# A fused attention and two-MLP kernel: TensorE's chunk loop written out, the state update moved up, and the first gate product begun before the last third of x

## The diff under test

Four edits. TensorE's loop over chunks 2 to 4 becomes a Python loop, so that its code is written out three times with constants in place of register values. On VectorE `next_state` moves from slot 6, behind the three additions of `result_in_blocks(..., 1)`, to slot 5, behind the four multiplications of `result_in_blocks(..., 0)` and ahead of `feed_lo`. `up` can do a part of its three blocks of x. TensorE's `first_chunk` ends with the first two blocks of the gate product, then the transposes of kg (`open_chunk(1)`), then the third block; chunk 1 leaves these out of its first slot.

```diff
-            def up(m, f, part):
+            def up(m, f, part, blocks=range(KC)):
...
-                for c in range(KC):
+                for c in blocks:
                     if f == 0 and part == 0:
                         pe.wait_ge(xlo_ready, m * KC + c + 1)
...
-                last.then_inc((gate_done, val_done)[part], 1)
+                if blocks[-1] == KC - 1:
+                    last.then_inc((gate_done, val_done)[part], 1)
...
                 transpose_x(0, 2)
                 transpose_next(G, MISC)
-
-            def chunk(c, m, last=False):
+                up(0, 0, 0, range(KC - 1))
+                open_chunk(1)
+                up(0, 0, 0, (KC - 1,))
+
+            def chunk(c, m, begun=False, last=False):
                 pe.wait_ge(td_ready, c * G + 1)
                 for g in range(G):
-                    for slot in range(SLOTS):
+                    for slot in range(1 if begun and g == 0 else 0, SLOTS):
...
-            chunk(1, 0)
-            with pe.Fori(2, NC - 1) as c:
+            chunk(1, 0, begun=True)
+            for c in range(2, NC - 1):
                 chunk(c, c - 1)
...
                 elif slot == 5:
                     result_in_blocks(dve, tt, n, c, g, 0)
+                    next_state(n - 1, (g - 1) % G, VAL)
                     feed_lo(m, FPU * g + 1)
                 elif slot == 6:
                     result_in_blocks(dve, tt, n, c, g, 1)
-                    next_state(n - 1, (g - 1) % G, VAL)
                     near_weights(n)
```

## The program it belongs to

```python
for t in range(S):                                   # attention, S = 768
    cur = einsum('bhd,bhe->bhde', u * k[t], v[t])
    y[t] = einsum('bhd,bhde->bhe', r[t], state + cur)
    state = w[t][..., None] * state + einsum('bhd,bhe->bhde', k[t], v[t])
x = y reshaped to (3072, 384)
x = (sigmoid(x @ w_gate) * (x @ w_val)) @ moe_w_out  # first MLP
h = maximum(x @ w_in, 0)
out = (h * h) @ moe2_w_out                           # second MLP
```

## The kernel as it stood

| what | value |
|---|---|
| time, median of 3 runs | 1051.55 us |
| time of the profiled execution | 1050.08 us |
| its span | 1048.1 us |
| PE busy | 1028.3 us (98%), 10338 instructions |
| PEld busy | 891.2 us (85%) |
| DVE busy | 613.4 us (59%) |
| ACT busy | 518.2 us (49%) |
| mean granted clock of TensorE | 0.998 |

### Its profile

How to read it: one execution, slowest core, us unless ns; L and a number is a source line. 1 busy time by engine, 2 the same in 40 slices (tenths; PEclk the granted TensorE clock), 3 DMA queues, 4 the chain that set the end, 5 groups by cost and what they waited for, 6 DMA issues and landing times.

```text
span 1048.1 us, 25299 instructions
## 1 busy us (share of the span) xinstructions
PE 1028.3 (98%) x10338; PEld 891.2 (85%) x10338; DVE 613.4 (59%) x1605; ACT 518.2 (49%) x1213; POOL 24.5 (2%) x48
## 2 busy tenths in 40 slices
PE   7989999999999999999999999999999999999998
PEld 7878888888788878888888888899998999989898
DVE  7888886877687777768765445242433424234232
ACT  5867756656656565566665444232322323223232
POOL 2011110000000000000000000000000000000000
PEclk9999999999999999999999999999999999999999
DMA  6353212222121121112100801001001010010000
GB/s 186 104 138 100 69 28 60 54 49 50 55 54 45 40 67 44 40 40 69 40 17 2 296 6 39 23 1 61 1 1 61 1 61 1 0 60 0 30 0 30
DMA packets 65697, 52.92 MB, mean 50 GB/s; under 512 B 29232, under 2 KB 58032, under 8 KB 65584
## 3 DMA queue, kind: packets, MB, share of 16 engines
q1 hardware_dynamic: 65152, 51.04, 16.6%
q10 hardware_dynamic: 432, 0.30, 0.1%
HBM read 41.88 MB, written 9.44 MB: 49 GB/s over the span
## 4 chain that ended last, share of the span: by engine, by line
PE 85%; DVE 8%; ACT 4%; issue 2%; POOL 0%; DVEq 0%; POOLq 0%; ACTq 0%
PE psum L842 24%; PE psum L844 24%; PE psum L843 24%; PE psum L668 3%; PE psum L660 2%; PE psum L741 2%; PE psum L746 1%; ACT rz L1032 1%; PE psum L775 1%; PE psum L705 1%; DVE kd L1401 1%; PE psum L812 1%; DVE rd L1393 1%; PE psum L821 1%; DVE g_lo L1551 1%
## 5 line engine op out<-in xcount | busy, mean ns | idle before, releaser
L1007 ACT CAST g_hi<-g_full 128x512 fp32r<-128x512 f32 x120 | 74.5, 621 | 272.8 <-PE psum L844 194.0
L1551 DVE TENSOR_TENSOR g_lo<-g_full,g_hi 128x512 fp32r<-128x512 f32 x120 | 82.7, 689 | 213.0 <-ACT g_hi L1007 213.0
L842 PE MATMUL psum<-x_hi,w_hi 128*128 128x512 f32 x432 | 172.9, 400 | 2.6 <-DVE state L1456 2.6
L844 PE MATMUL psum<-x_hi,w_lo 128*128 128x512 f32 x432 | 168.5, 390 | 0.0
L843 PE MATMUL psum<-x_lo,w_hi 128*128 128x512 f32 x432 | 168.4, 390 | 0.0
L1032 ACT ACTIVATE rz<-rd,head_mask 96x256 f32<-96x256 f32 x220 | 100.2, 506 | 21.6 <-DVE rd L1393 20.6
L842 PEld LDWEIGHTS psum<-x_hi,w_hi 128*128 128x128 f32 x432 | 81.2, 188 | 21.3 <-DVE state L1456 5.1
L844 PEld LDWEIGHTS psum<-x_hi,w_lo 128*128 128x128 f32 x432 | 81.1, 188 | 17.5
L843 PEld LDWEIGHTS psum<-x_lo,w_hi 128*128 128x128 f32 x432 | 81.3, 188 | 15.3
L842 PE MATMUL psum<-g_hi,w_hi 128*128 128x512 f32 x216 | 84.5, 391 | 0.0
L844 PE MATMUL psum<-g_hi,w_lo 128*128 128x512 f32 x216 | 84.1, 389 | 0.0
(11 more groups left out here) (154 smaller groups left out, 2098.6 us busy)
## 6 DMA issues: line engine op xcount, KB each, us to landing
w_raw<-in_moe_w_out SPq DMA_DIRECT2D x7, 768.0 KB, 6.1
vt<-in_v SPq DMA_DIRECT2D x48, 96.0 KB, 2.5
vn<-in_v SPq DMA_DIRECT2D x48, 96.0 KB, 2.6
x_scratch<-x_out SPq DMA_DIRECT2D x18, 256.0 KB, 2.3
x_in<-x_scratch SPq DMA_DIRECT2D x6, 768.0 KB, 4.9
out_y<-o_sb SPq DMA_DIRECT2D x5, 768.0 KB, 4.0
rt<-in_r SPq DMA_DIRECT2D x39, 96.0 KB
kt<-in_k SPq DMA_DIRECT2D x39, 96.0 KB
```

What stands on the lines that cost most here:

```text
L842: mm(o, a_hi, b_hi, start=first, stop=False, skip_group_check=True)
L844: return mm(o, a_lo, b_hi, start=False, stop=last, skip_group_check=True)
L1007: return nc.scalar.copy(hi, src).then_inc(ready, 1)
L1551: return tt(lo, src, hi.bitcast(F32), SUB).then_inc(ready, 1)
```

## Timing with the edit

Faster: a run takes 0.84% less time than it did.

The kernel after the change takes 1042.09 us, the median of five runs (1041.63 to 1042.55), against 1051.55 us (1048.69 to 1052.01) before on the same chip. The ratio is 0.9916 with a 95% interval of 0.9903 to 0.9930: faster by 0.84%.

The account below looks back on a forecast made before the run. TensorE was taken to bound the kernel, busy for 1028.3 of 1048.1 us, so only its gaps could be won. Loop 3.9, state 3.5 and first gate product 0.8 summed to 8.2 us: 1043.5 us, range 1040 to 1048.

Parts of the forecast that it names:

- the loop's jumps: TensorE's loop over chunks 2 to 4: two jumps back vanish when written out, winning 3.9 us.
- the wait for the state: TensorE's six waits for VectorE's state instructions should vanish, some 4.1 us, put at 3.5 us after a deduction for VectorE.
- the first gate product: TensorE before chunk 1: six matmuls fill the wait for the totals, winning 0.8 us.
- six losses of 0.7 us: TensorE's six state waits: starts 0.92 us apart where 0.23 is usual, some 4.1 us in all.
- nearly full in the second chunk: VectorE in the second chunk, where two of six state waits lie, may give some back: 4.1 us becomes 3.5.
- written-out code that stalls in being fetched: TensorE, chunks 2 to 4: two 1.9 us stalls per chunk, 11.4 us, giving 1054.8 us; slower by over 0.3%: 0.04.

## Looking back

### Why the prediction was right, and which step missed

The prediction was 1043.5 us from 1051.55 (1040 to 1048, faster by over 0.3% with a chance of 0.84); measured was 1042.09. The cause it named is the cause: TensorE's matmuls are unchanged (10338, 1028.3 us busy before, 1027.4 after), and gaps between them went. Of its three terms one was right (the loop's jumps, 3.9 us), one too small (the wait for the state, 4.4 us for a forecast of 3.5), and one had the wrong sign (the first gate product, 0.4 us lost for a forecast of 0.8 won). That the sum of the profiles, 7.9 us, is so near the 8.2 of the forecast is in part luck: the two misses have opposite signs.

**The main cause: the state update came too late, 3.5 us forecast, 4.4 to 4.9 measured.** Six times TensorE waited ahead of slot 7 for the two state instructions, because VectorE did g_lo and three additions first, none of which TensorE needed yet. With the state moved up alone the kernel took 1044.09 us, against 1050.78 before, and all six waits were gone. The transposes of rf at the end of each chunk are fixed places of the program and divide the span; with the jumps taken out, the five stretches between them were 4.4 us shorter in the profile. Between the kernel with the loop alone written out and the one with both the loop and the state changed, they were 4.9 us shorter. The medians differ by more, 6.7 and 5.8 us: in the first pair the two jumps also cost 1.5 us less and the profiled execution of the kernel before was 0.7 below its median, and in the second 0.9 lie ahead of the first of these transposes.

The count in the forecast, six losses of 0.7 us, was 4.1 and near; what was mis-sized was the deduction for a VectorE "nearly full in the second chunk" that "may give some of that back". VectorE was busy for 79.8 of the 98 us from 70 to 168 in the kernel before, and it gave nothing back: the additions end later, but what follows them does not. The kernel before and the kernel after show it on VectorE around 110 us. Before:

```profile
109.82 0.25 DVE L447 TENSOR_TENSOR vtmp<-vt,a_blk 128x96 f32<-128x96 f32 x1
109.99 0.69 DVE L1551 TENSOR_TENSOR g_lo<-g_full,g_hi 128x512 fp32r<-128x512 f32 x1
...
111.65 0.73 DVE L1456 SCALAR_TENSOR_TENSOR state<-psum,head_mask,decayed 96x192 f32<-96x192 f32 x2
112.31 1.72 DVE L1424 COPY_PREDICATED att<-near_mask,psum 32x128 f32<-32x128 int32 x5
```

After:

```profile
109.79 0.24 DVE L447 TENSOR_TENSOR vtmp<-vt,a_blk 128x96 f32<-128x96 f32 x1
109.96 0.73 DVE L1460 SCALAR_TENSOR_TENSOR state<-psum,head_mask,decayed 96x192 f32<-96x192 f32 x2
110.61 0.68 DVE L1555 TENSOR_TENSOR g_lo<-g_full,g_hi 128x512 fp32r<-128x512 f32 x1
...
112.26 1.72 DVE L1428 COPY_PREDICATED att<-near_mask,psum 32x128 f32<-32x128 int32 x5
```

The state begins 1.7 us earlier (the forecast had counted the additions alone, 0.97 us) and g_lo 0.6 us later, and the instruction behind the whole group starts at the same time. It is a reordering at no cost.

**The loop: 3.9 us forecast, 3.9 measured.** The two idle stretches ahead of the chunk's opening transposes (those of kg), 1.71 and 1.87 us, released by nothing, were the jumps back. With the loop alone written out the kernel took 1046.84 us, 3.9 less than before, and both were gone. The body was not faster: a chunk took 99.5 us with loop code and without. The size changes with the kernel around it, though. With the loop kept and the state moved up, the profile shows 1.3 and 1.1 us for the jumps, and with the state already moved up and the gate product left where it was, writing the loop out was worth 3.0 us by medians (1044.09 to 1041.05).

The way in which the forecast might have failed, written-out code that stalls in being fetched, did not happen. With the loop gone there is no idle time of TensorE without a releaser between 70 and 560 us. The traces have 81 packets on the instruction queue q8 with the loop, in both kernels that have it, and 76 without, in all four that do not. The Trainium skill, page "Runtime: NRT & Kernel Launch", section "Instruction fetch mechanics", says that sequential fetching is mostly hidden, while a taken branch whose target is outside the fetched window forces a fetch of the target's block before execution goes on. The trace agrees with the first half. For the second, the gap at the first jump, from 271.1 to 272.8 us, has no packet inside it, but the last packet ahead of it ran from 269.0 to 271.1 us. At all four jumps in two profiles TensorE went on 1.7 to 1.9 us behind the end of such a packet, and where these packets took 1.0 and 1.3 us instead of 2.1 the jumps cost less. That fits a fetch that TensorE waits for; no run tested it.

**The first gate product: 0.8 us won forecast, 0.4 us lost measured.** This is the step that failed: "Six matmuls fill the 0.8 us in which PE waited for the totals". They fill it, but six matmuls last 1.4 us, so the kg transposes start 0.4 us later (1.92 us behind the rf transposes instead of 1.49). Behind kg runs a chain through ScalarE and VectorE to g_full of the MLP's first step, and TensorE, now ahead, waits for it in the second step: 0.21 us for ScalarE's part and 0.66 us for VectorE's product. A sign of this had been visible before, a wait for the same g_full on the weight load at that place:

```profile
78.03 0.19 PEld L842 LDWEIGHTS psum<-x_hi,w_hi 128*128 128x128 f32 x1 [0.22 <-DVE g_full L1566]
```

The stretch was already set by the chain, not by TensorE. With the product put back whole the stretch from rf to the first pair products of the second chunk was 12.40 us instead of 12.78. With one third of the product ahead, which fits into the gap and does not delay kg, it was 12.39: nothing lost and nothing won. Filling a gap won nothing here.

The terms as the two profiles have them are 3.9 + 4.4 - 0.4 = 7.9 us, and 0.3 of a later start make the 7.6 of the spans. The medians differ by 9.5 us, since the profiled execution of the kernel before (1050.08 us) was 1.5 below its median and that of the kernel after 0.5 above its own. The kernel before scatters, and its times go with the granted clock: of eleven further runs the three at 1.000 took 1048.07 to 1048.93 us, the four at 0.998 1050.68 to 1051.19, and the four at 0.997 1050.78 to 1052.33. The profiles show where it differs. After the change the granted clock was 0.50 from 14 to 17 us, TensorE's level of 1.2 GHz (2.4 is the other), and 0.95 over the first 70 us; there it was 0.98 in the kernel before and 1.00 with the gate product put back, and the rf transposes behind this opening came at 70.27, 69.95 and 69.36 us. TensorE had waited 2.1 us for ks ahead of that stretch in all three, so this wait alone does not decide it. The clock is not all of it: with one third of the product ahead they came at 69.10 with a clock of 0.98, and runs at 0.998 of one kernel still lay 1.7 us apart. So a difference under about 1 us between two kernels was read from the stretches behind the opening, and not from the times.

### What to carry to other kernels

When one engine bounds the time and is busy for 98% of it, look for the instructions it waits for and ask what stands ahead of them in their own engine's queue: moving two instructions ahead of four that nobody awaited yet was worth more than anything else here. A gap on that engine is worth closing only if the engine sets the end of the stretch; look for the next place where it waits, even for 0.2 us on a weight load, and if a chain that starts behind the gap ends there, do nothing that delays the chain's start. The hardware loop on the bounding engine cost 1.1 to 2.0 us at each of its jumps back here, and nothing in the body.

### What the runs showed of the hardware

A jump back of TensorE's sequencer, over a body of about 100 us, cost TensorE 1.9 and 2.0 us in one profile and 1.3 and 1.1 us in another in which TensorE's code is the same. In all four cases it went on 1.7 to 1.9 us behind the end of the last packet on the instruction queue. The profile puts such idle time down to "issue", but once it named a VectorE instruction that had ended when the idle time began; that name was of no account. Three times the code in a straight line moved less over the instruction queue (76 packets) than the loop (81).
